# Two parts of the attention's reciprocal sums: made in PSUM behind the turning instead of in SBUF ahead of it

### Which function is being tuned?

```python
def _attn_ref(q, k, v):                      # q, k, v: (4, 8, 576, 64)
    ...
    scores = np.where(mask, scores + bias[None], -1000000000.0)   # window of 128
    scores = scores - np.max(scores, axis=-1, keepdims=True)
    attn = np.exp(scores)
    attn = attn / (np.sum(attn, axis=-1, keepdims=True) + 1e-09)
    return np.matmul(attn, v).astype(np.float32)

def reference(...):
    attn_out = _attn_ref(**attn_kwargs)
    x = np.ascontiguousarray(attn_out.transpose(0, 2, 1, 3)).reshape(B * S, H * D)
    x = _moe_ref(x=x, **moe_kwargs)      # 8 experts, all computed, weighted by 8 Sinkhorn iterations
    return _moe2_ref(x=x, **moe2_kwargs) # (g @ w_out), g = h * cos(h), h = x @ w_in
```

### What does the change do?

The addition of 1e-9 in place is gone: each sum is stored beside a constant 1e-9 and a reduction adds the two. The reciprocal goes straight to the turning as one F32 value (10 columns turned, not 20). Behind the turning VectorE makes the high part from PSUM, and then the low part from PSUM and the high part, in partitions 0 to 9 and 32 to 41 of `den_turned`; the rows between are cleared once and the spreading matrix has 42 rows. TensorE turns the reciprocals ahead of the last mixing product of the block instead of behind it.

```diff
--- before.py
+++ after.py
@@ -129,9 +129,9 @@
         ident, ident_at, _ = place("ident", [PART, PART], F32)
         route = place("route", [PART, ROWS, E], F32)[0]
         neg_max = place("neg_max", [PART, 4, 2], F32)[0]
-        sums = place("sums", [PART, 2, 2, QT_N], F32)[0]
-        rden = place("rden", [PART, 2, QT_N], F32)[0]
-        rden_parts = place("rden_parts", [PART, 2, 2, 2, QT_N], F32R)[0]
+        sums = place("sums", [PART, 2, 2, QT_N, 2], F32)[0]
+        den = place("den", [PART, 2, QT_N], F32)[0]
+        rden = place("rden", [PART, 2, 2, QT_N], F32)[0]
         sk_row = place("sk_row", [PART, 2, ROWS], F32)[0]
         sk_col = place("sk_col", [PART, 4, E], F32)[0]
         sk_max = place("sk_max", [PART, 4], F32)[0]
@@ -162,8 +162,8 @@
         last_at = y_at + 4 * (ROWS - PAIR_ROWS) * DM
         share = region(y_at, last_at)
         vv = share("vv", [PART, 2, QT_N, 2, D], F32)
-        spread = share("spread", [4 * QT_N, QT_N, 2, D], F32R)
-        den_turned = share("den_turned", [4 * QT_N, PART], F32R)
+        spread = share("spread", [LANES + 2 * QT_N, QT_N, 2, D], F32R)
+        den_turned = share("den_turned", [LANES + 2 * QT_N, PART], F32R)
         share = region(last_at, y_at + y_size)
         x_last = share("x_last", [PART, KC, PAIR], F32)
         share = region(hh_at, hl_at)
@@ -193,8 +193,8 @@
         consts, sums_clear = sem("consts"), sem("sums_clear")
         scored, biased, exped = sem("scored"), sem("biased"), sem("exped")
         turned, turn_act, turn_dve = sem("turned"), sem("turn_act"), sem("turn_dve")
-        mixed, den_ok, rden_raw, rden_hi, rden_ok = sem("mixed"), sem("den_ok"), sem("rden_raw"), sem("rden_hi"), sem("rden_ok")
-        spread_ok, den_mm, den_in = sem("spread_ok"), sem("den_mm"), sem("den_in")
+        mixed, den_ok, rden_ok = sem("mixed"), sem("den_ok"), sem("rden_ok")
+        spread_ok, den_mm, den_hi, den_in, den_clear = sem("spread_ok"), sem("den_mm"), sem("den_hi"), sem("den_in"), sem("den_clear")
         den_spread, den_out, x_out = sem("den_spread"), sem("den_out"), sem("x_out")
 
         wg_in, wg_ok, lg_mm, lg_out, lg_T, lg_sb = (sem("wg_in"), sem("wg_ok"), sem("lg_mm"), sem("lg_out"), sem("lg_T"),
@@ -483,10 +483,10 @@
                                         ALU.subtract).then_inc(op_ok, 1)
 
             pool.wait_ge(consts, CONSTS)
-            rows = ident[0:4 * QT_N, 0:4 * QT_N].rearrange("r (s h t) -> r s t h", s=2, h=2)
-            nc.gpsimd.tensor_tensor(spread[:, :, :, :], rows[:, 0, :, :].unsqueeze(3).to_broadcast([4 * QT_N, QT_N, 2, D]),
-                                    rows[:, 1, :, :].unsqueeze(3).to_broadcast([4 * QT_N, QT_N, 2, D]),
-                                    ALU.add).then_inc(spread_ok, 1)
+            rows = LANES + 2 * QT_N
+            parts = [ident[0:rows, at:at + 2 * QT_N].rearrange("r (h t) -> r t h", h=2).unsqueeze(3)
+                     .to_broadcast([rows, QT_N, 2, D]) for at in (0, LANES)]
+            nc.gpsimd.tensor_tensor(spread[:, :, :, :], parts[0], parts[1], ALU.add).then_inc(spread_ok, 1)
             nc.gpsimd.memset(wg_pad[:, :, :], 0.0).then_inc(const_step, 1)
             pool.wait_ge(wg_in, 16)
             pool.wait_ge(const_step, 5)
@@ -601,8 +601,7 @@
 
                 pe.wait_ge(rden_ok, m + 1)
                 pe.wait_ge(*copied(NG * m + NG - 1))
-                nc.tensor.transpose(den_bank[0:4 * QT_N, 0:PART],
-                                    rden_parts[:, m % 2, :, :, :].rearrange("p s h t -> p (s h t)").bitcast(F32),
+                nc.tensor.transpose(den_bank[0:2 * QT_N, 0:PART], rden[:, m % 2, :, :].rearrange("p h t -> p (h t)"),
                                     ident[:, :]).then_inc(den_mm, 1)
 
             def spread_den(m):
@@ -624,8 +623,8 @@
                     return
                 turn(n)
                 if g == 0 and m:
+                    turn_den(m - 1)
                     mix(3 * m - 1)
-                    turn_den(m - 1)
                 if g == 1 and m:
                     spread_den(m - 1)
                 if g in (3, 5):
@@ -738,8 +737,8 @@
 
             product(0, 0, 0)
             product(0, 0, 1)
+            turn_den(BLOCKS - 1)
             mix(ALL // 2 - 1)
-            turn_den(BLOCKS - 1)
             product(0, 0, 2)
             spread_den(BLOCKS - 1)
             product(0, 0, 3)
@@ -798,7 +797,7 @@
                     _, nq, _, kw = QT[t]
                     last = nc.scalar.activation(probs[0:nq, n % 4, j, 0:kw], probs[0:nq, n % 4, j, 0:kw], ACT.Exp,
                                                 bias=neg_max[0:nq, n % 4, j:j + 1], scale=-1.0,
-                                                accum_out=sums[0:nq, m % 2, h, t:t + 1])
+                                                accum_out=sums[0:nq, m % 2, h, t, 0:1])
                 last.then_inc(exped, 1)
 
             def turn_out(n):
@@ -818,7 +817,7 @@
 
 
             act.wait_ge(consts, CONSTS)
-            act.wait_ge(sums_clear, 1)
+            act.wait_ge(sums_clear, 2)
             nc.scalar.activation(sk_max[:, 3:4], ident[:, 0:1], ACT.Exp)
             for n in range(-2, ALL):
                 stage(n)
@@ -956,7 +955,10 @@
         @block.vector
         def _(dve):
             dve.sem_inc(y_ok, PAIR_ROWS)
-            nc.vector.memset(sums[:, :, :, :], 1.0).then_inc(sums_clear, 1)
+            nc.vector.memset(sums[:, :, :, :, 0:1], 1.0).then_inc(sums_clear, 1)
+            nc.vector.memset(sums[:, :, :, :, 1:2], 1.0e-9).then_inc(sums_clear, 1)
+            nc.vector.memset(den_turned[:, :].bitcast(F32), 0.0).then_inc(den_clear, 1)
+            dve.wait_ge(den_clear, 1)
             dve.wait_ge(consts, CONSTS)
 
             def add_bias(n):
@@ -985,25 +987,25 @@
                 nc.vector.tensor_copy(probsT[:, n % 4, 0:width], turn_bank(n)[:, 0:width]).then_inc(turn_dve, 1)
 
             def divide(m):
+
                 dve.wait_ge(exped, (m + 1) * NG)
-                nc.vector.tensor_scalar(sums[:, m % 2, :, :], sums[:, m % 2, :, :], 1.0e-9, None, ALU.add).then_inc(den_ok, 1)
-                dve.wait_ge(den_ok, m + 1)
                 if m:
                     dve.wait_ge(rden_ok, m)
-                nc.vector.reciprocal(rden[:, :, :], sums[:, m % 2, :, :]).then_inc(rden_raw, 1)
-                dve.wait_ge(rden_raw, m + 1)
+                nc.vector.tensor_reduce(den[:, :, :], sums[:, m % 2, :, :, :], AX.X, ALU.add).then_inc(den_ok, 1)
+                dve.wait_ge(den_ok, m + 1)
                 if m >= 2:
                     dve.wait_ge(den_mm, m - 1)
-                nc.vector.tensor_copy(rden_parts[:, m % 2, 0, :, :], rden[:, :, :]).then_inc(rden_hi, 1)
-                dve.wait_ge(rden_hi, m + 1)
-                nc.vector.tensor_tensor(rden_parts[:, m % 2, 1, :, :], rden[:, :, :],
-                                        rden_parts[:, m % 2, 0, :, :].bitcast(F32), ALU.subtract).then_inc(rden_ok, 1)
+                nc.vector.reciprocal(rden[:, m % 2, :, :], den[:, :, :]).then_inc(rden_ok, 1)
 
             def den_copy(m):
+
                 dve.wait_ge(den_mm, m + 1)
                 if m:
                     dve.wait_ge(den_spread, m)
-                nc.vector.tensor_copy(den_turned[:, :], den_bank[0:4 * QT_N, 0:PART]).then_inc(den_in, 1)
+                nc.vector.tensor_copy(den_turned[0:2 * QT_N, :], den_bank[0:2 * QT_N, 0:PART]).then_inc(den_hi, 1)
+                dve.wait_ge(den_hi, m + 1)
+                nc.vector.tensor_tensor(den_turned[LANES:LANES + 2 * QT_N, :], den_bank[0:2 * QT_N, 0:PART],
+                                        den_turned[0:2 * QT_N, :].bitcast(F32), ALU.subtract).then_inc(den_in, 1)
 
             def x_out_pair(m):
```

### Where does the old version spend its time?

How to read it: one execution, slowest core, us unless ns; L and a number is a source line. 1 busy time by engine, 2 the same in 40 slices (tenths; PEclk the granted TensorE clock), 3 DMA queues, 4 the chain that set the end, 5 groups by cost and what they waited for, 6 DMA issues and landing times.

```text
span 2038.3 us, 32727 instructions
## 1 busy us (share of the span) xinstructions
PE 2017.0 (99%) x10806; PEld 1799.3 (88%) x10806; DVE 1006.2 (49%) x2102; ACT 690.9 (34%) x1657; POOL 679.3 (33%) x643
## 2 busy tenths in 40 slices
PE   8999999999999999999999999999999999999999
PEld 6778888998998998998998989989989898998998
DVE  7874454553433434433433434434344357766766
ACT  6762121221221221222212212212212354655655
POOL 4454523141423222241414222231414597423210
PEclk9999999999999999999999999999999999999999
DMA  4576753554635545535546446445446578644644
GB/s 141 169 257 273 284 220 147 237 191 175 257 150 215 226 172 204 232 150 219 215 154 253 180 185 237 190 175 237 172 194 245 199 301 312 258 169 197 234 156 156
DMA packets 99146, 424.97 MB, mean 208 GB/s; under 512 B 28432, under 2 KB 28432, under 8 KB 93968
## 3 DMA queue, kind: packets, MB, share of 16 engines
q1 hardware_dynamic: 99088, 424.20, 54.3%
HBM read 386.42 MB, written 37.75 MB: 208 GB/s over the span
## 4 chain that ended last, share of the span: by engine, by line
PE 96%; DVE 3%; issue 1%; ACT 0%; POOL 0%; DVEq 0%; ACTq 0%; POOLq 0%
PE bank L652 33%; PE bank L669 31%; PE mix_bank L669 16%; PE mix_bank L652 9%; PE bank L577 2%; PE mix_bank L594 2%; PE bank L556 2%; PE bank L614 1%; DVE h_lo L1212 0%; PE bank L686 0%; DVE probs L972 0%; DVE rden_parts L997 0%; DVE h_turn L1198 0%; DVE bias L1042 0%; PE bank L725 0%
## 5 line engine op out<-in xcount | busy, mean ns | idle before, releaser
L652 PE MATMUL bank<-ring,w 128*128 128x384 f32 x3960 | 723.0, 335 | 4.8 <-issue 2.8
L652 PEld LDWEIGHTS bank<-ring,w 128*128 128x128 f32 x3960 | 690.7, 188 | 12.9 <-issue 4.6
L669 PE MATMUL bank<-w,h_hi 128*128 128x512 f32 x1920 | 592.7, 390 | 0.1
L830 ACT ACTIVATE h_turn<-bank 128x384 f32<-128x384 f32 x360 | 176.4, 490 | 1019.2 <-PE bank L652 1017.8
L669 PEld LDWEIGHTS bank<-w,h_hi 128*128 128x128 f32 x1920 | 359.2, 188 | 72.9 <-DVE h_lo L1212 0.5
L669 PE MATMUL bank<-w,h_lo 128*128 128x512 f32 x960 | 374.8, 390 | 0.0
L669 PE MATMUL mix_bank<-w,h_hi 128*128 128x512 f32 x960 | 297.1, 391 | 2.0 <-DVE h_lo L1212 2.0
L433 POOL CAST w<-raw 128x512 fp32r<-128x512 f32 x80 | 51.9, 649 | 619.6 <-PE bank L652 619.6
L1118 DVE SCALAR_TENSOR_TENSOR h_lo<-bank,h_hi 128x384 fp32r<-128x384 f32 x288 | 159.7, 555 | 155.9 <-ACT h_hi L835 151.4
L1141 DVE SCALAR_TENSOR_TENSOR y<-bank,route,y 128x512 f32 x168 | 120.4, 751 | 197.2 <-PE bank L669 195.7
L652 PE MATMUL mix_bank<-ring,w 128*128 128x384 f32 x1080 | 216.6, 334 | 0.0
(11 more groups left out here) (117 smaller groups left out, 1779.8 us busy)
## 6 DMA issues: line engine op xcount, KB each, us to landing
ring<-operands SPq DMA_DIRECT2D x420, 768.0 KB, 8.0
operands<-staged SPq DMA_DIRECT2D x42, 768.0 KB, 4.6
raw<-in_wA SPq DMA_DIRECT2D x20, 1024.0 KB, 10.4
raw<-in_wB SPq DMA_DIRECT2D x20, 1024.0 KB, 6.2
k_raw<-in_kT SPq DMA_DIRECT2D x16, 288.0 KB, 2.9
q_raw<-in_qT SPq DMA_DIRECT2D x16, 288.0 KB, 3.4
out<-y SPq DMA_DIRECT2D x18, 256.0 KB, 2.4
vv<-in_v SPq DMA_DIRECT2D x32, 128.0 KB, 2.8
```

The lines of the kernel that those rows point to most:

```text
L652: last = nc.tensor.matmul(bank[4 * f + PRODUCT_BANK[i]][:, 0:TOK], w1[:, i, w, c, fs], ring[:, i, x, c, :], start=(c == 0 and s == 0 and i ...
L669: last = nc.tensor.matmul(bank[Y_BANK[SUB * j + n]][:, :], h[:, j, f, ns], w2[:, w, f, :], start=(f == order[0] and s == 0), stop=(f == or ...
L830: nc.scalar.activation(h_turn[:, j, f, :], bank[src][:, 0:TOK], ACT.Copy, scale=scale).then_inc(kept, 1)
```

### How fast was the old version?

| | before |
|---|---|
| median of 3 runs | 2037.98 us |
| the profiled execution | 2040.11 us |
| span of the profile | 2038.3 us |
| PE busy | 2017.0 us (99%) |
| PEld busy | 1799.3 us (88%) |
| DVE busy | 1006.2 us (49%) |
| ACT busy | 690.9 us (34%) |
| POOL busy | 679.3 us (33%) |

### What happened to the run time?

The edit hardly moved the run time (-0.44%).

The kernel after takes 2029.15 us (median of 5 runs, 2025.73 to 2030.49), against 2037.98 us before (5 runs, 2034.68 to 2039.67): a ratio of 0.9956, with a 95% interval of 0.9942 to 0.9970. That is 8.8 us less. The profiled execution of after took 2025.73 us (span 2023.9), the shortest of its five, and that of before 2040.11 us, longer than any of the five of before, so the two traces differ by 14.4 us, more than the medians do.

A forecast was written before the change was run, and what follows sets the result against it. TensorE was taken to set the attention's pace except where VectorE, held by GpSimd, came late. Some 12 us before 126 us, plus 2 lost at the end, left 9 us of gain: 2029.0 us, range 2022.0 to 2036.5.

The forecast's parts named there:

- The hold: Attention, VectorE's addition and cast: held where GpSimd works, up to 1190 and 1611 ns; a reduction should behave like the reciprocal (216 ns).
- The work behind the turning: Cast and subtraction reading PSUM: 0.28 us each; the extra 0.3 us hidden, since turning starts 0.6 us sooner.
- The sum: Attention blocks above 7.87 us: some 12 us before 126 us, 2 more in the last block; 9 us left as gain.
- 2 more at the end: Last attention block: 2 us above 7.87, lost because the first expert's loads start at 139 us behind GpSimd's operands.
- the five that it named: Attention blocks around 15, 25, 83, 93 and 104 us, claimed to be above 7.87 us by about 2 us each.
- the discount from 12 to 9 us: Attention: 9 us of gain are left if most stalls go and the clock recovers in most stretches.
- The clock: TensorE in attention: idles, then granted clock falls to 0.51 to 0.59 in four stretches, 22.5 us together; recovers in most.
- The strongest way to the other side: Attention: GpSimd holds the reduction, or spreading is 0.3 us late in 16 blocks: 2043 us; slower by over 0.2%: chance 0.07.

### Why was the prediction right: VectorE was late in five blocks, and GpSimd held it?

**The main cause.** Before the change two small operations of VectorE on 128x10, the addition of 1e-9 and the cast to the high part, were held by GpSimd's operations, so that the sums of five blocks of the attention took 2.16 to 2.47 us instead of 0.83 (in one of the five the subtraction was held too, for 0.35 us). TensorE waited for VectorE behind them and in part ran at half clock. Two kernels show it from both sides. The kernel before with only these two operations made as reductions, which nothing held (164 to 173 ns each), took 2029.44 us, the time of the kernel after. The kernel after with 1.75 us of idle reciprocals in the same five blocks, none of them held, took 2037.86 us, the time of before. The loss lies in the delay, and the delay came from the hold. One such block of the kernel before, start us and busy us, 2.29 us in all, of which the cast takes 1.61:

```profile
92.83 0.18 DVE L989 TENSOR_SCALAR sums<-sums 128x10 f32<-128x10 f32 x1
...
94.95 0.17 DVE L999 TENSOR_TENSOR rden_parts<-rden,rden_parts 128x10 fp32r<-128x10 f32 x1
```

**The hold.** The forecast read it from a cast that began while GpSimd subtracted and ended with it, and took the reduction to be as free as the reciprocal. Both were right: in the kernel after the reduction takes 165 to 172 ns and the reciprocal 215 to 217 ns, also inside an operation of GpSimd. In the traces of all the kernels here, 57 of the small operations of the sums that read SBUF took at least 0.08 us more than the 0.17 us of their shortest, and each of the 57 ended 0.01 to 0.04 us behind the end of an operation of GpSimd. The Trainium skill states this in "SBUF — State Buffer", section "Who interferes with whom": VectorE's copy, cast and tensor_scalar from SBUF to SBUF can enter a mode that shares a port pair with GpSimd, a reduction cannot on trn2, and an instruction with two SBUF inputs meets GpSimd's reads. The traces show the waiting, not the mode, and agree in all three: at most 1611 ns for the cast and 172 for the reduction, and 1423 for the subtraction with two inputs in SBUF where addition and cast were reductions.

**The work behind the turning.** Forecast were two operations of 0.28 us each, hidden because the turning starts earlier. Measured were 279 and 280 ns, and an undisturbed block of the attention takes mostly 7.83 us instead of 7.87. The two operations read PSUM (the second also the high part in SBUF) and write the parts to SBUF, and none was held: 278 to 281 ns in all 16 blocks, also while GpSimd worked. The order by itself brings nothing that can be told from no change: put into the kernel before alone it gave 2038.24 us. Nor was the move to PSUM needed: with the two reductions alone, order and splitting as before, the kernel took 2029.44 us.

**The sum.** Forecast were some 12 us before 126 us, in five blocks by about 2 us each and by less elsewhere, and 2 more at the end that would be lost at the experts' first loads. The 12 us hold, but lie unevenly: the five that it named were 1.1 to 3.4 us longer than 7.87. In the two profiles the sums of block 14 start at 124.25 instead of 136.49 us, 12.2 us earlier; the attention ends 14.5 us earlier; the experts' first loads start 12.0 and the second layer's first product 12.1 us earlier. The term that was mis-sized is the discount from 12 to 9 us for stalls and slow stretches that would stay: none of either stayed inside the attention. The medians moved by 8.8 us all the same, against 12.1 at that product and 14.4 in the two profiled spans. That the forecast of 9 us meets 8.8 is therefore in part luck: the discount did not come about, and the gap between profiles and medians, which was not forecast, took its place. The profile from which the 12 us were read is of an execution 2.1 us above the median, and that of after is of one 3.4 us below. 2.3 of the 14.4 us lie behind the second layer's first product, where the change touches nothing. Another piece of such a difference is seen in other profiles: with the order alone changed in the kernel before, with one or two copies from SBUF to SBUF put into the kernel after, and with the delays in it, the sums of block 0 began at 16.2 to 16.6 us, where the profiles of before and after show 14.7 and 14.8. In these four, eight products of scores at 11.8 us took 1.65 us, as they do at 88 us in the kernel before where the granted clock is 0.51, and 0.93 us in before and after; the granted clock of the rows reads 1.00 at 11.8 us in all of them. That is up to 1.8 us on work which the edits do not touch. The rest of the gap between profiles and medians was not traced.

**The clock.** The forecast said that TensorE idles and pays twice, and counted on its recovery. The granted clock did recover, from 0.59, 0.51 and 0.52 to 1.00 in the same stretches, and the recovery is part of the gain; in such a stretch eight products of scores took 1.65 us instead of 0.93. How large its part is, no run separates: one delay of 1.75 us made the next sums 1.15 us late where the clock stayed at 1.00, and 2.0 us where it fell. But a delay does not bring the low level by rule. In the kernel with the delays, of the three equal delays in a row, at 80, 89 and 99 us, only the middle one was followed by a stretch near 0.5, that is 1.2 GHz (clock 0.79 over 92 to 98 us). The idle pieces of TensorE were 0.59 and 0.44 us behind the first, without a fall, and 0.71 and 0.46 us behind the second, with one. The length of these pieces alone does not tell the two apart, as in the kernel before pieces of 0.56 and 0.44 us had a fall behind them (0.57 over 98 to 100 us):

```profile
96.19 0.60 PE L594 MATMUL mix_bank<-probsT,vv 128*64 128x64 f32 x8 [0.56 <-DVE probsT L985]
...
97.44 0.52 PE L577 MATMUL bank<-ident,probs 128*128 128x128 f32 x3 [0.44 <-issue]
```

In "TensorE: Matmul & The Clock Gate", section "HAM oscillation — how this bites in real kernels", the Trainium skill tells of a kernel whose waits for DMA put the clock back to half speed again and again; by the rows here, falls come behind waits for VectorE, and behind idle pieces as short as these, too.

**The strongest way to the other side** was that GpSimd holds the reduction too, or that the longer work behind the turning makes each spreading late. Neither came: the longest reduction took 172 ns, and the blocks did not grow.

### What carries over to other kernels?

Where VectorE and GpSimd work at once, look at the spread of durations of one line, not at its mean: a 173 ns cast with a longest of 1611 ns is held, and the cure can be a form of the same work that was never held here (a reduction, a reciprocal, a source in PSUM) without changing how much work there is. Take out all held operations that stand in series in front of the same wait: with the addition alone taken out, the waiting moved to the two operations behind it (9.5 us against 8.4) and the time was 2035.20 us. What counts is how late the sum of them makes the critical engine, not how long they wait: 4.0 us of waiting in a subtraction cost 0.3 us in the medians where the other two operations were free, and a copy held for 1.5 us in the last block ended while TensorE was waiting for the experts' operands anyway.

### What did the runs show of the hardware that was not expected?

- A subtraction with two inputs in SBUF waits for GpSimd as the cast does, up to 1423 ns (172 at the median) where addition and cast were reductions, and up to 1698 ns where the addition alone was. In the kernel before it took at most 518 ns: where the cast had been held to the end of GpSimd's operation, the subtraction began just ahead of the next one (94.95 against 94.96 us).
- The waiting and the time do not go in step. With 8.4 us of waiting the kernel takes 2038 us, with 4.0 us 2029.4, with 3.5 us 2030.2, with two copies in series (0.1 and 0.36 us over their shortest in the mean, 7.5 us in all) 2031.9 us, and with the order alone changed and 10.9 us of waiting 2038.2 us.
- Behind idle pieces of 0.71 and 0.46 us on TensorE, 1.25 us apart, came a stretch at half clock; behind pieces of 0.59 and 0.44 us in the same run came none, but behind 0.56 and 0.44 us in the kernel before one did.
